# Routing set-up and first-expert choice divided over attention tiles, with slot reads on ScalarE and block tables moved

### Which function is being tuned?

```python
def _attn_ref(q, k, v):                       # B, H, S, D = 4, 8, 768, 64
    gamma = 1.0 - 2.0 ** (-5.0 - np.arange(H, dtype=np.float32))
    for t in range(S):
        state = gamma[None, :, None, None] * state + np.einsum('bhd,bhe->bhde', k[:, :, t], v[:, :, t])
        y[:, :, t] = scale * np.einsum('bhd,bhde->bhe', q[:, :, t], state)

def _moe_ref(x, modality_id, w_gate, modality_bias, w1, w2):   # N, D, E, F = 3072, 512, 8, 1024
    logits = x @ w_gate + modality_bias[modality_id]
    e_idx = np.argmax(logits, axis=1)
...
    for e in range(E):
        mask = e_idx == e
        h = np.maximum(x[mask] @ w1[e], 0.0)
        out[mask] = gate_w[mask, None] * (h @ w2[e])

# _moe2_ref: the same without modality_bias, its rows also scaled by sigmoid(x @ w_output_gate)
# reference: attention -> rows of 512 -> _moe_ref -> _moe2_ref
```

### What does the change do?

The set-up `prepare` is divided: the bias part runs ahead of the first tile, the rest after tile (0, 3) and no more after (0, 1). The choice of the first expert uses `max` and `max_index` in place of compare and reduce steps and signals `first_known` once the expert and its four row numbers are there; what describes it further (`describe_first`) follows two tiles later. The reads of `meta` for blocks 0 and 1 go from SyncE, where they stood behind four weight loads, to ScalarE within the last attention chunk. The block tables stand between the splits of weight pieces 5 and 6, and what the later weight loads need (`loads`) is divided from them and follows piece 7.

```diff
@@ -128,6 +128,7 @@
         f_cnt = sb("f_cnt", [P, E], F32)
         f_cand = sb("f_cand", [P, E], F32)
         f_one = sb("f_one", [P, 3], F32)
+        f_top = sb("f_top", [P, E], mybir.dt.uint32)
         f_late = sb("f_late", [1, 2], F32)
         f_first = sb("f_first", [P, E], F32)
         f_other = sb("f_other", [P, E], F32)
@@ -352,9 +353,7 @@
             def read_slots(j):
 
                 wait(sp, meta_in, j * 16)
-                if j < 2:
-                    row = sp.value_load(t_row[0:1, j:j + 1], min_val=0, max_val=E * REGION)
-                elif j < KNOWN:
+                if j < KNOWN:
                     known = sp.value_load(t_early[0:1, 0, j - 2:j - 1], min_val=1, max_val=2)
                     col = sp.value_load(t_early[0:1, 1, j - 2:j - 1], min_val=2, max_val=2 * KNOWN - 1)
                     sp.wait_ge(rows_known, known)
@@ -370,9 +369,6 @@
             chosen = sp.value_load(t_first[0:1, 0:1], min_val=0, max_val=E - 1)
             for ch in range(STAGES):
                 load_first(chosen, ch)
-            sp.wait_ge(early_slots, EARLY * 16)
-            read_slots(0)
-            read_slots(1)
             for ch in range(STAGES, NCH):
                 load_first(chosen, ch)
             for j in range(2, KNOWN + 1):
@@ -686,8 +682,9 @@
 
             def read_slots(j):
 
-                act.wait_ge(meta_in, j * 16)
-                row = act.value_load(t_row[0:1, bass.ds(j + KNOWN, 1)], min_val=0, max_val=E * REGION)
+                wait(act, meta_in, j * 16)
+                at_row = j if isinstance(j, int) else j + KNOWN
+                row = act.value_load(t_row[0:1, at(at_row)], min_val=0, max_val=E * REGION)
                 act.dma_start(meta[:, at(j)].rearrange("p a n -> p (a n)"), slots[bass.ds(row, P)]).then_inc(meta_in, 16)
 
             def chunk_exp(k):
@@ -715,6 +712,12 @@
                 for b in range(B):
                     tile(c, b)
                     if c == C - 1:
+                        if b == 1:
+                            act.wait_ge(first_known, 1)
+                            act.wait_ge(early_slots, EARLY * 16)
+                            read_slots(0)
+                        if b == 2:
+                            read_slots(1)
                         for ch in FIRST_PARTS[b]:
                             first_part(ch)
 
@@ -1006,7 +1009,7 @@
 
             v = nc.vector
 
-            def prepare():
+            def prepare_bias():
 
                 dve.wait_ge(small_in, 32)
                 m_i = r_i[:, 0, 0:NT]
@@ -1021,12 +1024,16 @@
                 link(v.tensor_tensor(r_d[:, 0:NT], bias_sb[:, 1].unsqueeze(1).broadcast_to(per),
                                      m_f.unsqueeze(2).broadcast_to(per), ALU.mult))
                 link(v.tensor_tensor(bias_of[:], bias_of[:], r_d[:, 0:NT], ALU.add))
+
+            def prepare_routing():
+
                 dve.wait_ge(fixed_in, 16)
                 link(v.tensor_copy(from_r[:], fix("from")), v.tensor_copy(ones_r[:], fix("ones")),
                      v.tensor_copy(a_base[:], fix("region")), v.memset(r_nb[:, 0:1], 0.0), v.memset(f_u[:, 0:1], 1.0),
                      v.tensor_copy(entries[:, :, 0], fix("row")), v.tensor_scalar(entries[:, :, 3], fix("token"), float(AWAY), None, ALU.add),
                      v.tensor_copy(entries[:, :, 2].bitcast(F32), fix("token")))
 
+            prepare_bias()
             dve.wait_ge(consts_in, 16)
 
             def weigh(c, b):
@@ -1118,25 +1125,27 @@
 
             def choose_first():
 
-                most, pick1, row = f_one[:, 0:1], f_one[:, 1:2], f_one[:, 2:3]
+                most, number, row = f_one[:, 0:1], f_one[:, 1:2], f_one[:, 2:3]
                 link(v.tensor_tensor(f_cnt[:], a_base[:], fix("region"), ALU.subtract))
-                link(v.tensor_reduce(most, f_cnt[:], AXX, ALU.max))
-                link(v.tensor_scalar(f_cand[:], f_cnt[:], most, None, ALU.is_equal))
-                link(v.tensor_tensor(f_cand[:], f_cand[:], fix("rev"), ALU.mult))
-                link(v.tensor_reduce(pick1, f_cand[:], AXX, ALU.max),
-                     v.tensor_scalar(most, most, -float(P), None, ALU.add))
-                link(v.tensor_scalar(f_first[:], f_cand[:], pick1, None, ALU.is_equal),
-                     v.tensor_scalar(t_first[:], pick1[0:1], -1.0, float(E), ALU.mult, ALU.add),
-                     v.tensor_scalar(f_late[:], fix("block")[0:1, 2:KNOWN], float(P), most[0:1], ALU.mult, ALU.is_gt))
-                link(v.tensor_tensor(f_cand[:], f_first[:], fix("region"), ALU.mult),
-                     v.tensor_scalar(f_other[:], f_first[:], -1.0, 1.0, ALU.mult, ALU.add),
-                     v.tensor_scalar(t_early[:, 0], f_late[:], 1.0, None, ALU.add),
+                link(v.max(f_cand[:], f_cnt[:]))
+                link(v.max_index(f_top[:], f_cand[:], f_cnt[:]))
+                link(v.tensor_copy(number, f_top[:, 0:1]))
+                link(v.tensor_copy(t_first[:], number[0:1]),
+                     v.tensor_scalar(row, number, float(REGION), None, ALU.mult))
+                link(v.tensor_scalar(t_row[:, 0:KNOWN], fix("block")[0:1, 0:KNOWN], float(P), row[0:1], ALU.mult, ALU.add))
+                dve.sem_inc(first_known, 1)
+
+            def describe_first():
+
+                most, number = f_cand[:, 0:1], f_one[:, 1:2]
+                link(v.tensor_scalar(f_one[:, 0:1], most, -float(P), None, ALU.add),
+                     v.tensor_scalar(f_first[:], fix("expert"), number, None, ALU.is_equal))
+                link(v.tensor_scalar(f_other[:], f_first[:], -1.0, 1.0, ALU.mult, ALU.add),
+                     v.tensor_scalar(f_late[:], fix("block")[0:1, 2:KNOWN], float(P), f_one[0:1, 0:1], ALU.mult, ALU.is_gt))
+                link(v.tensor_scalar(t_early[:, 0], f_late[:], 1.0, None, ALU.add),
                      v.scalar_tensor_tensor(t_early[:, 1], f_late[:], float(KNOWN), fix("block")[0:1, 2:KNOWN],
                                             ALU.mult, ALU.add))
-                link(v.tensor_reduce(row, f_cand[:], AXX, ALU.add))
-                link(v.tensor_scalar(t_row[:, 0:KNOWN], fix("block")[0:1, 0:KNOWN], float(P), row[0:1], ALU.mult, ALU.add))
                 dve.sem_inc(rows_known, 1)
-                dve.sem_inc(first_known, 1)
 
             def rest_first(ch):
                 dve.wait_ge(whi_ready, ch + 1)
@@ -1147,8 +1156,8 @@
             for c in range(C):
                 for b in range(B):
                     tile(c, b)
-                    if c == 0 and b == 1:
-                        prepare()
+                    if c == 0 and b == 3:
+                        prepare_routing()
                     if c > 0 and b == 1:
                         choose(c - 1)
                     if c > 0 and b == 2:
@@ -1157,6 +1166,8 @@
                         place(c - 1)
                     if c == PICK + 2 and b == 0:
                         choose_first()
+                    if c == PICK + 2 and b == 2:
+                        describe_first()
                     if c == C - 1:
                         for ch in FIRST_PARTS[b]:
                             rest_first(ch)
@@ -1167,11 +1178,8 @@
             rest_first(4)
             weigh_chunk(C - 1)
             place(C - 1)
-            rest_first(5)
             dve.wait_ge(xfull_ready[0], 2)
             v.tensor_tensor(x_lo[:], x_full[:], x_hi[:].bitcast(F32), ALU.subtract).then_inc(xlo_ready[0], 1)
-            rest_first(6)
-            rest_first(7)
 
             f0 = lambda k: r_e[0:1, k]
             base, ce = r_ce[:, 0:E], r_ce[0:1, 1:E + 1]
@@ -1218,6 +1226,9 @@
                 v.tensor_scalar(t_off[0:1, 0:NB], r_ib[:, 1], float(SLOT), None, ALU.mult).then_inc(tables_ready, 1)
                 v.tensor_copy(t_tot[0:1, 0:1], f_ce[0:1, E:E + 1])
                 v.tensor_scalar(t_end[0:1, 0:1], f_ce[0:1, E:E + 1], -1.0, None, ALU.add).then_inc(blocks_known, 1)
+
+            def loads():
+
                 link(v.tensor_scalar(t_last[:], f_r[0:1, E:E + 1], -1.0, None, ALU.add),
                      v.tensor_copy(used_keep[:], f_r[0:1, E:E + 1]),
                      v.tensor_tensor(f0(0), f_first[0:1], f_u[0:1, 1:E + 1], ALU.add),
@@ -1352,7 +1363,11 @@
                     dve.wait_ge(whi_ready, load * NCH + (ch + 1))
                     v.tensor_tensor(w_lo[:, cols], raw, w_hi[:, cols].bitcast(F32), ALU.subtract).then_inc(w_ready, 1)
 
+            rest_first(5)
             tables()
+            rest_first(6)
+            rest_first(7)
+            loads()
             used = dve.value_load(t_last[0:1, 0:1], min_val=0, max_val=E - 1) + 1
             blocks_through_loads(0)
 
```

### Where does the old version spend its time?

The page is one execution under the profiler, slowest core; times in us unless marked ns, Lnnn a source line. Parts: engine busy times, 40 slices in busy tenths (PEclk is TensorE's granted clock), DMA queues, the critical chain, the costliest instruction groups (busy, mean ns, idle before and its releaser), DMA issues. The chain is left out here.

```text
span 922.1 us, 18748 instructions
## 1 busy us (share of the span) xinstructions
PE 868.9 (94%) x5217; PEld 722.1 (78%) x5218; DVE 333.2 (36%) x543; ACT 314.5 (34%) x558; POOL 472.7 (51%) x464
## 2 busy tenths in 40 slices
PE   8999979899999999999998768999999999999993
PEld 4899967688888888888887447888888888888872
DVE  3888865730000250000014782353400483343400
ACT  1222225243343343343344103333433433443340
POOL 5355535454444554444446344566555566656542
PEclk9999988999999999999999769999999999999996
DMA  8889854551111152101104234244411463433100
GB/s 294 272 255 268 226 194 104 177 177 46 28 41 37 47 152 88 34 34 46 31 23 132 70 89 145 67 149 159 132 45 38 120 207 122 136 118 109 62 11 22
DMA packets 34459, 103.96 MB, mean 113 GB/s; under 512 B 10378, under 2 KB 10538, under 8 KB 31872
## 3 DMA queue, kind: packets, MB, share of 16 engines
q1 hardware_dynamic: 17136, 71.47, 25.9%
q0 software_dynamic: 10096, 25.71, 8.3%
q10 hardware_dynamic: 7200, 6.41, 2.0%
HBM read 87.39 MB, written 20.89 MB: 117 GB/s over the span
## 5 line engine op out<-in xcount | busy, mean ns | idle before, releaser
L577 PE MATMUL ps<-w_all,h_hi 128*128 (+1 forms) x864 | 276.4, 401 | 6.9 <-POOL h_lo L927 6.3
L553 PE MATMUL ps<-w_all,x_hi 128*128 (+1 forms) x864 | 244.0, 404 | 2.3 <-issue 1.3
L1351 DVE CAST w_all<-stage 128x1024 f32 (+1 forms) x80 | 74.7, 934 | 472.5 <-PE ps L553 395.0
L577 PEld LDWEIGHTS ps<-w_all,h_hi 128*128 128x128 f32 x864 | 159.6, 190 | 41.3 <-issue 7.8
L553 PEld LDWEIGHTS ps<-w_all,x_hi 128*128 128x128 f32 x864 | 160.6, 191 | 37.2 <-issue 3.3
L577 PE MATMUL ps<-w_all,h_lo 128*128 (+1 forms) x432 | 171.0, 396 | 0.0
L920 POOL TENSOR_TENSOR x_lo<-x_full,x_hi 128x512 fp32r<-128x512 f32 x57 | 77.6, 1361 | 150.7 <-ACT x_full L732 150.6
L927 POOL TENSOR_TENSOR h_lo<-h_full,h_hi 128x512 fp32r<-128x512 f32 x108 | 140.0, 1320 | 28.7 <-ACT h_hi L744 28.0
L553 PE MATMUL ps<-w_all,x_lo 128*128 (+1 forms) x432 | 136.8, 397 | 1.4 <-POOL x_lo L920 1.4
L1353 DVE TENSOR_TENSOR w_all<-stage,w_all 128x1024 f32 (+1 forms) x80 | 119.8, 1498 | 10.6
L736 ACT ACTIVATE h_sb<-ps 128x1024 f32<-128x1024 f32 x54 | 55.4, 1026 | 172.1 <-PE ps L553 172.1
(11 more groups left out here) (214 smaller groups left out, 882.8 us busy)
## 6 DMA issues: line engine op xcount, KB each, us to landing
stage<-weights SPq DMA_DIRECT2D x88, 512.0 KB, 4.1
qkv_sb<-qkv SPq DMA_DIRECT2D x20, 1024.0 KB, 7.6
x_rows<-x_sb ACTq DMA_DIRECT2D x24, 256.0 KB, 6.1
qkv_sb<-qkv SPq DMA_DIRECT2D x4, 768.0 KB, 6.1
decay_sb<-decay SPq DMA_DIRECT2D x1, 774.0 KB, 8.9
xg<-y_rows,gather_idx POOLq DMA_INDIRECT x31, 3.5
xg<-x_rows,gather_idx POOLq DMA_INDIRECT x29, 3.4
out<-y_sb,scatter_idx POOLq DMA_INDIRECT x28, 2.8
```

Of the source, the lines that this page charges most:

```text
L553: mm = pe.matmul(ps[:, H_BANK + n], x[:, k * P:(k + 1) * P], w[:, cols_at(off, k * FF + n * 512)], start=(k == 0 and first), stop=(k == KD ...
L577: mm = pe.matmul(ps[:, O_BANK], h[:, f * P:(f + 1) * P], w[:, cols_at(off, KD * FF + f * DM)], start=(f == 0 and first), stop=(f == KF - 1 ...
L1351: v.tensor_copy(w_hi[:, cols], raw).then_inc(whi_ready, 1)
```

### What were the times without the change?

| | before |
|---|---|
| time, median of 3 runs | 928.69 us (926.06 to 930.0) |
| the profiled execution's own time | 923.88 us |
| its span | 922.1 us |
| granted TensorE clock, mean | 0.966 |
| PE / PEld busy | 868.9 us (94%) / 722.1 us (78%) |
| DVE / ACT / POOL busy | 333.2 / 314.5 / 472.7 us |
| HBM read / written | 87.39 / 20.89 MB |

### What happened to the run time?

The edit cost 0.58% of the run time.

The changed kernel takes 932.65 us (median of 20 runs) against 927.24 us for the kernel before (20 runs): ratio 1.0058, 95% interval 1.0041 to 1.0076. It is slower, by 5.4 us.

The account below looks back on a forecast made before the run. TensorE was taken to set the pace where the change acts, waiting for set-up. Gains less the tables' charge, 2.4 + 3.0 + 3.4 + 2.2 - 1.5 = 9.5 us, gave 919.2 us, range 911 to 925.5 us.

Parts of the forecast that it names:

- 1.5 us charged for the tables ahead of two splits: At block 0's second product, which wants weight piece 6: the block tables standing ahead of two splits cost 1.5 us.
- The divided set-up gives back about 2.4 us: After tile (0, 1), where TensorE waits 2.97 us for VectorE's set-up: dividing the set-up gives back about 2.4 us.
- The shorter choice gives 3.0 us of wait and 3.4 us of clock: After the first expert's choice: 3.0 of the 3.68 us wait goes, and 3.4 us of slow clock behind it.
- The slot reads leave the queue of the weight loads, so the gather moves forward with attention: 2.2 us of its wait: At the first gather: reads off the weight loads' queue let it move forward, saving 2.2 of TensorE's 2.59 us wait.
- The case named for a slower kernel: ScalarE held by the wait for slot read 0: Last tiles and weight splits kept back, TensorE at low clock twice more: about 934 us; chance of slower 0.05.

### Why was the prediction wrong?

The forecast was 919.2 us, a gain of 9.5; the kernel lost 5.4 us. The main cause of the loss is the move of the block tables ahead of two weight splits. With that part alone undone the changed kernel took 927.89 us, ratio 0.9996 to the kernel before; with that part alone put into the kernel before, it took 932.95 us, ratio 1.0044, against 1.0058 for the whole change.

Why there was no gain for this loss to be set against is a second failure, and the larger share of the miss. The forecast had TensorE 11.0 us ahead (2.4 + 3.0 + 3.4 + 2.2) when it turns block 0, that is, transposes its gathered rows. The traces show it there at 137.10 us, against 137.09 before: nothing of the 11.0 us. Behind that point the tables cost 6.4 us in the traces in place of the 1.5 us charged.

- **1.5 us charged for the tables ahead of two splits.** This is the term that turned the result. VectorE first splits block 1's rows, for which it waits until 154.86 us, so the tables began only 0.8 us earlier than before (156.60 against 157.39) and ended at 165.83 us (before: 166.46). The split of weight piece 6 came behind that, while block 0's product with `w2` wanted it near 163.4 us. TensorE stood still for 3.79 us, and then the granted clock was 0.50, so the rest, 2.83 us at full clock, took 5.26 us. That product began 0.67 us late, and the turn of block 2 behind it was 7.09 us late: 6.4 us for the term. By the measured times the term is worth 4.1 us (0.44%, put alone into the kernel before) to 5.8 us (0.62%, undone alone). The sum was there to be worked out beforehand: tables ending at 166.46 us less two splits (2.4 us) plus one (1.2 us) is 165.3 us, against a need at 159.75 plus four steps of 0.70, so 162.6 us: an estimate of 2.7 us of wait from rows of the kernel before (3.79 measured), and the low clock behind it. The forecast charged that clock behind the waits it saw go, and not behind the one that it saw come.

- **Part of this was given back and lost again.** Before, TensorE waited 2.63 us to enter the loop over the later blocks, and its first product of block 2 began at 0.59 of the clock; neither happened after, so the delay fell to 3.55 us. But GpSimd takes its work in order: it waited 10.80 us for block 2's `x_full`, issued the gather of block 3 at 177.17 us where it had been 169.57, and TensorE then waited 1.57 us for that gather and 1.59 us for `h_lo`. The delay was 6.36 us at block 3 and still 6.38 us at 513 us. The spans of the two traces differ by 8.7 us; what came on top after 513 us is not explained. With the splits first, TensorE waited for neither.

- **The divided set-up gives back about 2.4 us.** The division itself was near this size; what failed is the early place of the bias part, and by the last attention chunk the changed kernel's trace was 2.97 us late. The bias part was put where VectorE is idle, but it waits for its own small load, which landed at about the same time as the constants for tile (0, 0), and then runs ahead of the tile. The changed kernel's timeline, from the first step of the bias part to the first tile's work:

```profile
10.35 0.18 DVE L1016 TENSOR_SCALAR r_i<-mod_sb 128x24 int32<-128x24 int32 x1 [10.23 <-DMA bias_sb<-bias]
...
10.56 1.12 DVE L1019 CAST r_s<-r_i 128x24 f32<-128x24 int32 x1
...
12.71 1.30 DVE L1026 TENSOR_TENSOR bias_of<-bias_of,r_d 128x192 f32<-128x192 f32 x1
14.05 0.69 DVE L1047 TENSOR_TENSOR kd_sb<-qkv_sb,decay_sb 128x512 f32<-128x512 f32 x1
```

  That last row started at 10.06 us before. Two of the steps took 1.12 and 1.30 us where they took 0.18 and 0.36 us before, while GpSimd ran its `qd_sb` steps (10.36 to 11.64 and 12.46 to 13.79 us). TensorE waited 6.16 us (1.99 before) for the first tile's scores to be weighed and went on at a clock of 0.50. In the three traces with the early bias part the scores of tile (5, 1) began at 114.90 to 116.70 us; in the two with it back after tile (0, 1), at 111.78 and 112.81 us; in the trace of the kernel before, at 113.73 us. So the division without the early place gave 0.9 to 2.0 us. Such a difference between single traces is weak: the kernel before with only the tables moved, whose attention is the same, reached this point at 120.09 us. The times say more. With the bias part back, and the rest left as changed, the kernel took 931.01 us, ratio 1.0031, where the changed kernel gave 1.0058; with the splits first as well, 924.72 us, ratio 0.9959 where the splits alone gave 0.9996. So the early place cost 2.5 to 3.4 us; each of the two differences is about as large as its own uncertainty, and both point the same way.

- **The shorter choice gives 3.0 us of wait and 3.4 us of clock.** The mechanism was right, though the dependent steps fell from nine to six and not by half. The wait fell from 3.68 to 1.45 us, the clock stayed at 1.00, and from tile (5, 1) to tile (5, 3) TensorE gained 5.4 us (from 2.97 late to 2.41 early).

- **The slot reads leave the queue of the weight loads, so the gather moves forward with attention: 2.2 us of its wait.** This failed, and it took 2.4 of the choice's 5.4 us with it. Read 0, which fetches block 0's rows of `slots`, waits for the last scatter into `slots`, which GpSimd issues 2.0 us after the scores of tile (5, 1) begin, so a shorter choice does not bring it forward. Its row in the trace before, and in the changed kernel's:

```profile
115.76 0.97 POOL L858 DMA_INDIRECT slots<-entries,slot_idx  x1 [0.30 <-issue]
```

```profile
118.74 0.97 POOL L861 DMA_INDIRECT slots<-entries,slot_idx  x1 [0.30 <-issue]
```

  From this issue to the turn of block 0 it took 21.3 us before, 18.4 us in the changed kernel, 17.9 to 18.4 us in all four traces with the reads on ScalarE, and 22.8 us with the reads alone put back on SyncE. So choice and reads together brought the turn 3.0 us forward against attention, where the forecast had 3.0 + 3.4 + 2.2 = 8.6 us. TensorE, 5.4 us faster through the last tiles, waited 5.01 us for the gather in place of 2.59. A late attention is not the reason: with the bias part put back it still waited 4.75 us. In the changed kernel the late start of 2.97 us then used up the 3.0 us. Nor was the queue what held the read: in the changed kernel the scatters took 5.0 to 6.8 us to land and read 0 was issued 7.1 us behind the last of them (8.3 us before, with the longer choice), and with the reads back on SyncE, behind four weight loads, 6.4 us behind it. The Trainium skill (Trainium Kernel Development and Optimization, Key Constraints) says that DMAs issued from the SP, ACT and POOL queues share the same DMA engines and interleave, so that another issuing engine saves issue time only. The traces agree on the order of size: read 0 took 6.3 us from issue to landing on ScalarE's queue, and 7.3 us on SyncE's before the change.

- **The case named for a slower kernel: ScalarE held by the wait for slot read 0.** It was held (4.9 us ahead of the first weight split), but the reads put back on SyncE gave 934.87 us, ratio 1.0070: no gain. There the turn of block 0 came 4.0 us later, which may hide one; with only the splits put first, ScalarE was held for the same 4.9 us and the loss was gone, so it is not the main cause.

By the tables' move and the early bias part the change thus lost 0.44 to 0.62% and 0.27 to 0.37% (differences of the ratios), and what is left of it gained 0.41% over the kernel before (interval 0.17 to 0.65%).

### What carries over to other kernels?

Before work is moved ahead of a piece that another engine will wait for, set down when that engine wants the piece and when the moved work can start at the earliest; the difference is a wait, and what the clock does behind the wait belongs to its price. Idle time at the start of a program is no free place for work that needs a load of its own: it starts when that load has landed, here about when the real work could. A gain ahead of a transfer is kept only as far as the transfer itself comes earlier, so follow what releases it back to its first link.

### What did the runs show of the hardware?

Single short steps of VectorE took many times as long as their neighbours, and ended together with GpSimd's work. In the changed kernel's timeline a step of 8 elements took 3.27 us between neighbours of 0.15 and 0.16 us:

```profile
158.01 0.98 POOL L861 DMA_INDIRECT slots<-entries,slot_idx  x1 [0.30 <-issue]
158.14 0.16 DVE L1201 TENSOR_TENSOR_SCAN f_r<-fixed_sb,f_u 128x9 f32<-128x9 f32 x1
...
158.33 3.27 DVE L1202 TENSOR_TENSOR f_base<-f_ce,f_other 128x8 f32<-128x8 f32 x1
...
159.00 2.57 POOL L930 TENSOR_TENSOR h_lo<-h_full,h_hi 128x512 fp32r<-128x512 f32 x2
```

It ended (161.60) with GpSimd's two `h_lo` (161.57), although its record begins ahead of theirs, while an indirect DMA was being issued. In each of the seven traces one step of the tables took 3.06 to 3.27 us and ended within 0.05 us of the two `h_lo`; it was not the same step in all of them, so the step itself is not the reason. About a third of the 9.2 us that the tables take is this. The step of the choice that took 1.90 us (119.14 to 121.04) ended with GpSimd's `qd_sb` (121.01) in the same way. The Trainium skill (SBUF — State Buffer, Who interferes with whom) states that a VectorE instruction with two SBUF inputs contends with a GpSimd instruction that reads SBUF, that one in a two-port mode contends with GpSimd as well, and that whoever issues first holds the shared port pair for its whole instruction while the other is blocked. The trace fits the blocking, with 3.27 us for the step with two inputs; on who goes first it differs, as this step's record begins 0.67 us ahead of the two `h_lo`, behind the start of the indirect DMA's issue, and ends behind them. Which steps ran in a two-port mode no run shows.

Not expected either: with the reads back on SyncE the first gather took 7.3 us from issue to the turn (133.81 to 141.09), with them on ScalarE 3.9 us (133.20 to 137.10). In that stretch the DMA engines moved 270 GB/s in the first and 139 GB/s in the second. The windows of the kernel with the reads back:

```profile
134.00:138.00 4.00, 0.00 (x0) 0.00 (x0) 1.72 (x2) 0.20 (x1) 3.80 (x3) 0.62 0.77 270
```

and of the changed kernel:

```profile
134.00:138.00 4.00, 0.90 (x5) 0.93 (x6) 3.90 (x5) 3.04 (x5) 1.59 (x2) 0.63 0.48 139
```

ScalarE, not held, had its first weight split at 127.51 us and not 133.01, which let the next weight loads out early, into the gather's way. In the other three traces with the reads on ScalarE the same stretch took 3.8 to 4.0 us, and in the two traces of the kernel before, whole and with the tables moved, 4.8 and 5.6 us. That the gather was slowed by these loads is argued from the rows; no run isolated it.

The clock behind a wait was not the same from one execution to the next. After the wait of 2.97 us at tile (0, 3), TensorE went on at a granted clock of 1.00 (28 to 36 us) in the trace of the kernel before, and at 0.50 in that of the same kernel with only the tables moved, whose attention is the same.
